# Reordering the hand-over from the chunk stage to the first feed-forward layer: weight splits, gate columns and two transposes change places

**Profile.** One profiled execution on the slowest core, in us unless ns is written; L12 is line 12 of the kernel. 1 busy time (PEld: TensorE's weight loads), 2 busy tenths in 40 slices (PEclk: granted clock), 3 DMA queues, 4 the chain that ended last, 5 costly groups with the idle time before them and its releaser, 6 DMA issues.

```text
span 472.9 us, 6554 instructions
## 1 busy us (share of the span) xinstructions
PE 464.6 (98%) x2534; PEld 407.5 (86%) x2534; DVE 176.7 (37%) x339; ACT 185.4 (39%) x348; POOL 113.3 (24%) x104
## 2 busy tenths in 40 slices
PE   8989999999999999999999999999999999999997
PEld 5878888888988888988888888888888888888886
DVE  8866353433443434334222244222232222322223
ACT  5954756362543527224433453222232222322222
POOL 4586675824031120000554442000000000000000
PEclk9999999999999999999999999999999999999999
DMA  5877755322313152000222300000010000100001
GB/s 154 243 246 228 215 155 148 112 75 74 98 51 105 44 192 98 1 0 2 96 94 94 106 36 1 0 1 0 1 56 1 0 1 0 57 1 1 0 1 55
DMA packets 18118, 33.67 MB, mean 71 GB/s; under 512 B 2385, under 2 KB 12340, under 8 KB 18088
## 3 DMA queue, kind: packets, MB, share of 16 engines
q1 hardware_dynamic: 17752, 32.25, 22.0%
q10 hardware_dynamic: 176, 0.66, 0.5%
q0 software_dynamic: 160, 0.35, 0.3%
HBM read 31.17 MB, written 2.04 MB: 70 GB/s over the span
## 4 chain that ended last, share of the span: by engine, by line
PE 94%; POOL 3%; DMA 1%; DVE 1%; issue 0%; SPq 0%; POOLq 0%; DVEq 0%
PE bank L533 54%; PE bank L550 27%; PE bank L434 4%; PE bank L459 4%; PE bank L450 1%; POOL w_lo_end L1042 1%; PE bank L485 1%; PE bank L473 1%; PE bank L515 1%; PE bank L407 1%; DMA arow<-a_lo 1%; POOL w_lo_mid L1042 1%; POOL x_n L1014 1%; POOL w_lo L1042 0%; DMA i_row<-i_in 0%; DMA vk<-vk_in 0%
## 5 line engine op out<-in xcount | busy, mean ns | idle before, releaser
L879 DVE TENSOR_TENSOR h_ff<-bank,s_ff 128x512 f32<-128x512 f32 x72 | 49.8, 692 | 191.0 <-PE bank L533 190.8
L533 PE MATMUL bank<-xt,w_hi 128*128 128x512 f32 x360 | 118.7, 395 | 0.5 <-issue 0.5
L697 ACT CAST h_hi<-h_ff 128x512 fp32r<-128x512 f32 x72 | 44.5, 618 | 135.2 <-DVE h_ff L879 132.2
L690 ACT ACTIVATE s_ff<-bank 128x512 f32<-128x512 f32 x72 | 43.1, 598 | 135.7 <-PE bank L533 135.6
L533 PE MATMUL bank<-xt,w_lo 128*128 128x512 f32 x216 | 84.5, 391 | 0.0
L533 PEld LDWEIGHTS bank<-xt,w_hi 128*128 128x128 f32 x360 | 65.7, 188 | 12.2 <-issue 0.9
L885 DVE TENSOR_TENSOR h_lo<-h_ff,h_hi 128x512 fp32r<-128x512 f32 x72 | 51.7, 718 | 54.2 <-ACT h_hi L697 54.2
L533 PE MATMUL bank<-xt,w_hi_end 128*128 128x512 f32 x180 | 59.3, 394 | 0.0
L533 PE MATMUL bank<-xt,w_hi_mid 128*128 128x512 f32 x180 | 59.3, 394 | 0.0
L533 PEld LDWEIGHTS bank<-xt,w_lo 128*128 128x128 f32 x216 | 40.6, 188 | 8.8
L550 PE MATMUL bank<-w_hi,h_hi 128*128 128x320 f32 x144 | 45.1, 313 | 0.0
(11 more groups left out here) (114 smaller groups left out, 658.2 us busy)
## 6 DMA issues: line engine op xcount, KB each, us to landing
w_raw<-w_in SPq DMA_DIRECT2D x24, 544.0 KB, 3.8
vk<-vk_in SPq DMA_DIRECT2D x12, 344.0 KB, 3.4
levels<-a_scratch SPq DMA_DIRECT2D x7, 512.0 KB
k<-kq_in SPq DMA_DIRECT2D x11, 180.0 KB
y<-rows_t SPq DMA_DIRECT2D x12, 160.0 KB, 1.9
q<-kq_in SPq DMA_DIRECT2D x10, 180.0 KB
q_blk<-kq_in SPq DMA_DIRECT2D x22, 60.0 KB
osig_b<-o_in SPq DMA_DIRECT2D x8, 160.0 KB, 3.2
```

The costliest lines, as they stand in the source:

```text
L533: mm = pe.matmul(up_bank(u, gv)[:, :], w_part(low, f, (gv * 3 + kt) * P, P), xt[:, xb * TOK + g * TG:xb * TOK + (g + 1) * TG], start=(j == ...
L690: act.activation(s_ff[u % 2][:, :], up_bank(u, 0)[:, :], ACT.Sigmoid if u < UNITS // 2 else ACT.Copy).then_inc(act_s, 1)
L697: act.copy(h_hi[u % 2][:, :], h_ff[u % 2][:, :]).then_inc(act_h, 1)
L879: dve.tensor_tensor(h_ff[u % 2][:, :], up_bank(u, 1)[:, :], s_ff[u % 2][:, :], ALU.mult).then_inc(dve_h, 1)
```

**Starting point.**

| what | value |
| --- | --- |
| time, median of 3 runs (lowest to highest) | 474.74 us (474.71 to 477.08) |
| the profiled execution: its time, its span | 474.71 us, 472.9 us |
| TensorE busy | 464.6 us, 98% |
| VectorE, ScalarE, GpSimd busy | 176.7, 185.4, 113.3 us |
| TensorE busy from 24 to 28 us, from 28 to 36 us | 4.00 of 4.00 us, 6.39 of 8.00 us |
| granted TensorE clock | 1.00 |
| `w_high` of one tile on ScalarE, `w_low` on GpSimd | 1.10 us, 2.5 us |
| `gate_cols(2)`: copy at 23.31 us, exponential at 23.42 us | 0.21 us, 0.23 us |
| `x_high` of one chunk on ScalarE, `x_low` on VectorE | 0.48 us, 0.42 + 0.29 us |
| `values(3)` on TensorE | 2.4 us, ends at 28.9 us |
| `combine(3)` on VectorE | starts at 28.91 us, ends at 30.04 us |
| `open_x` of one chunk on GpSimd | 0.32 + 0.86 us |
| issue of `load_v(3)` | at 20.22 us |

**Computes.**

```
for t in range(S):                       # per batch and head
    m_new  = max(f[t] + m, i[t])
    f_stab = exp(f[t] + m - m_new);  i_stab = exp(i[t] - m_new);  m = m_new
    C = f_stab * C + i_stab * outer(v[t], k[t])
    n = f_stab * n + i_stab * k[t]
    y[t] = sigmoid(o[t]) * (C @ q[t]) / max(|n . q[t]|, 1)
x = y as (1536, 320)
x = (sigmoid(x @ w_gate) * (x @ w_val)) @ w_out      # 320 -> 1536 -> 320
x = ((x @ w_a) * (x @ w_b)) @ w_out2                 # 320 -> 1536 -> 320
```

**Change tried.** Seven places of the four compute queues and of the load queue:

- loads (SyncE): `load_v(3)` before `load_scaled(3)`. The first waits for the values and the state product of chunk 1; `load_w(0)` comes after both.
- TensorE: the transposes of chunk 3 before its state product.
- ScalarE: `w_high(0)` from behind `x_high(1)` to the place ahead of `gate_cols(2)`; `w_high(1)`, `x_high(2)` and `x_high(3)` ahead of the exponentials of chunk 4; `w_high(2)` from unit 0 to the place ahead of it.
- VectorE: `x_low(3)` and `state_part(3)` ahead of the products of chunk 4.
- GpSimd: `w_low(0)` ahead of `open_x(2)` and `weigh_v(3)`, `open_x(3)` ahead of the decays, `w_low(2)` from unit 0 to the place ahead of it.

```diff
@@ loads (SyncE)
             load_v(2)
+            load_v(3)
             load_scaled(3)
-            load_v(3)
             load_w(0)
@@ TensorE
             scores(4, 0)
+            turn(3)
             to_state(3)
-            turn(3)
             scores(4, 1)
@@ ScalarE
             weigh(3, 0)
             weigh(3, 1)
+            w_high(0)
             gate_cols(2)
             x_high(0)
             x_high(1)
-            w_high(0)
             act.wait_ge(ld_dec, 16)
             act.activation(dec[:, :], dec[:, :], ACT.Exp).then_inc(act_dec, 1)
+            w_high(1)
+            x_high(2)
+            x_high(3)
             act.wait_ge(act_cols, 5)
             weigh(4, 0)
-            x_high(2)
             weigh(4, 1)
-            x_high(3)
-            w_high(1)
-
-            W_AT = {0: (2,), 1: (3, 4), 3: (5, 6), 4: (7, 8), 6: (9, 10), 7: (11,)}
+            w_high(2)
+
+            W_AT = {1: (3, 4), 3: (5, 6), 4: (7, 8), 6: (9, 10), 7: (11,)}
@@ VectorE
             state_part(2)
             x_low(2)
+            x_low(3)
+            state_sum(2)
+            state_part(3)
             product(4, 0)
-            state_sum(2)
-            x_low(3)
-            state_part(3)
             product(4, 1)
             state_sum(3)
@@ GpSimd
             weigh_v(2)
             scale_q(3)
+            w_low(0)
+            open_x(2)
             weigh_v(3)
-            open_x(2)
-            w_low(0)
+            open_x(3)
             pool.wait_ge(act_dec, 1)
             decay(2)
-            open_x(3)
             decay(3)
             scale_q(4)
             pool.wait_ge(act_cols, 6)
             weigh_v(4)
             w_low(1)
-
-            W_AT = {0: (2,), 1: (3, 4), 3: (5, 6), 4: (7, 8), 6: (9, 10), 7: (11,)}
+            w_low(2)
+
+            W_AT = {1: (3, 4), 3: (5, 6), 4: (7, 8), 6: (9, 10), 7: (11,)}
```

**Estimate beforehand.** TensorE, busy 98% of the span, was taken as the bound, so its idle time is nearly kernel time. The first up projection starts 2.5 us later, old gaps hidden: 474.7 + 2.5 = 477.2 us, range 475.2 to 478.8.

**Outcome.** The edit cost 1.5% of the run time.

The changed kernel takes 482.84 us (median of 4, 480.96 to 484.1) against 474.98 us of the kernel before beside it: ratio 1.0152, 95% interval 1.0105 to 1.0201. (The ratios here are estimated from the single executions; the quotient of the two medians is 1.0165.) It is slower by 7.9 us by the medians, three times the 2.5 us that were forecast.

The account below looks back on a forecast made before the run.

Parts of the forecast that it names:

- the 2.5 us that were forecast: First up projection starts near 37.3 us instead of 34.84 us; this shift was expected to stay to the end.
- the wait and its place: Before the transposes of chunk 1: tile 0 lands at 27.6 us, so they start about 30.4 us instead of 25.96 us.
- the two old gaps: TensorE idle before the first up projection, 1.09 and 0.52 us: at best 1.6 us removed, taken as hidden in the chain.
- whose gap it was: 1.09 us put before the transposes of chunk 2, waiting for GpSimd; the split of tile 0 was to leave its way.
- the speed of the chain behind the wait: Chunk 1 transposes to first up projection: values 2.9, combine 1.1, gate 1.2, transposes 0.4, copy 0.5, subtraction 0.75: 6.9 us.
- nothing is given back or lost later: After the first up projection: order nearly kept, ScalarE has slack for tile 2's cast, so the 2.5 us shift stays.
- The strongest way to a smaller loss: Tile 0 loads in 3.8 us from issue at 22.2 us, landing at 26.0 us: 0.9 us late, 475.6 us.

**Why the prediction was wrong.**

**The main cause.** The cast of weight tile 0 on ScalarE, moved ahead of the gate columns and of the copy for chunk 0, holds ScalarE until the tile lands (28.0 us). The transposes of chunk 1 wait for the subtraction on VectorE that follows this copy, so TensorE stands idle for 4.6 us, and its granted clock falls from 1.00 to 0.50 for 10 us. TensorE's own work up to the first up projection, 7.3 us of matmuls at the full clock, then takes 10.7 us. With this one line put back the changed kernel took 476.8 us instead of 482.8; with this line alone moved in the kernel before it took 481.3 us instead of 475.0.

**Right: the wait and its place.** The prediction read from the profile that the tile had landed only at 27.0 us before (issued at 20.62 us, 6.4 us to landing), and that its cast began at once, so that an earlier place in ScalarE's list could not start it earlier, only hold up what stood behind. It took a landing at 27.6 us and the transposes of chunk 1 at 30.4 us; measured were 28.0 and 30.65 us. The Trainium skill, page "PSUM — Partial Sum Buffer", section "Engine vs sequencer instructions", says that the queue of ScalarE is strictly first in, first out; the trace agrees, with a 0.2 us copy standing ready behind a cast that waits for 5.19 us.

**Right: the two old gaps are hidden, not won.** The 1.6 us of idle time in front of the first up projection were counted as absorbed by the new chain. After, TensorE has no gap between 30.65 and 41.39 us, and with the clock held at 1.00 it has one of 0.17 us in this stretch.

**Misread, without effect on the sum: whose gap it was.** The prediction put the old wait of 1.09 us in front of the transposes of chunk 2 and said that the change takes the split of tile 0 out of GpSimd's way there. The program's order and the timeline before give it to chunk 3: the transposes of chunk 2 ran at 29.85 us without a wait, and those of chunk 3 at 32.91 us.

```profile
29.85 0.49 PE L485 MATMUL bank<-consts,x_n 128*128 128x128 f32 x3
32.91 0.55 PE L485 MATMUL bank<-consts,x_n 128*128 128x128 f32 x3 [1.09 <-POOL x_n L1014]
```

For chunk 3 the split stands ahead of the output gate in both kernels; for chunk 2 the change moves the split ahead of it, into the way (the 1.70 us below).

**Wrong: the speed of the chain behind the wait.** The step that failed is the 6.9 us from the transposes of chunk 1 to the first up projection, added up from durations at the full clock. It measured 10.74 us, because TensorE ran it at 1.2 GHz until 38.6 us: the 16 value matmuls of chunk 3 took 3.34 us instead of 1.75. With 19 matmuls of no use put into the wait the clock stayed at 1.00, the same stretch took 7.30 us, and the kernel 477.58 us, close to the 477.2 us of the prediction; the first up projection started at 38.23 us instead of the 37.3 us of the sum. So the sum priced the wait nearly right and left out what a wait does to the clock.

The path had a second, smaller gap. The 6.9 us follow chunk 3 through VectorE, GpSimd and ScalarE; the matmuls that TensorE has in its list for this stretch were not added up. They are busy for 7.28 us in the kernel before, and for 7.13 of the 7.30 us with the clock held. So even at the full clock TensorE's own list filled the stretch but for 0.17 us, 0.4 us above the sum, and when the clock halves there is no idle time to take it up.

By the medians the loss of 7.9 us divides into 2.6 us that stay when the clock is held (the wait, and whatever else the change costs) and 5.3 us of clock; by the two profiled executions the clock is 3.2 us of span. Why these two figures differ is not shown: the changed kernel's executions took 480.96 to 484.1 us, the fastest and the slowest at the same mean clock of 0.989. The Trainium skill, page "TensorE: Matmul & The Clock Gate", section "What's actually happening", states that the clock is gated by how busy TensorE has recently been and has two levels, 1.2 and 2.4 GHz; the trace agrees, with 1.00 and 0.50 as its levels in longer stretches.

**Right: nothing is given back or lost later.** From the first up projection to the end it is 438.1 us in both profiles. The cast of tile 2 ahead of unit 0, the transposes of chunk 3 ahead of their state product and the new order on VectorE cost nothing measurable: with the cast of tile 0, the load order and the split of tile 0 put back and all the rest of the change kept, the kernel took 474.8 us against 475.1 us.

**Not named: two small costs inside the change.** With the cast back, 1.8 us of loss were left (476.8 against 475.0 us). In the profile they appear as a wait of 0.68 us for the scaled queries of chunk 3, whose load now goes out behind one that waits for TensorE, with a fall of the clock behind it in that execution. With the load order back too, 1.70 us of waiting for GpSimd stood before the transposes of chunk 2, since it splits tile 0 first: 476.0 us, ratio 1.0012, 0.9995 to 1.0029, which does not exclude that no loss is left at this point. With the split back as well none is (474.8 us, 0.9973 to 1.0). The single steps of this series are at the edge of what the intervals separate; its ends are clear of each other.

**The strongest way to a smaller loss** was put at a landing at 26.0 us. It did not come: in the profiles of the kernels with the cast ahead, the cast began between 27.7 and 28.4 us.

**What to carry to other kernels.**

Before work that waits for a load is moved forward in an in-order queue, compare its start with the landing of the load: if it began the moment its data came, the move buys nothing and all that it is moved ahead of now waits for the load. Price a new idle time of TensorE twice, once for the wait and once for the matmuls behind it at half clock; here the change with a wait of 4.6 us cost 7.9 us, and 2.6 us with the clock held. To tell the two apart, put independent matmuls into the wait: if the kernel gets faster with more work, the clock was the cost. For the stretch behind the wait add up TensorE's own matmuls too, and not only the chain through the other engines; the longer of the two counts.

**What the runs showed of the hardware that was not expected.**

- The clock fell 2.3 us into an idle time of TensorE (last matmul ended at 26.06 us, clock down from 28.38 us) and came back only after TensorE had worked from 30.65 to about 38.6 us without a gap, on small matmuls. In the kernel before with the cast alone moved it fell 2.0 us into one (28.67 to 30.7 us) and came back at about 41 us.
- Short waits can come before a fall too: one of 0.68 us did (clock 0.63 in the microsecond from 28 us on, then 0.50 to 35 us, in an execution of 477.73 us), and in two executions of the same kernel hardly any time was spent at the low clock (0.999 and 1.000). A wait of 1.70 us in the kernel with cast and load order back and the one of 1.09 us in the kernel before left it at 1.00 in their profiled executions. But both have other executions with a mean clock of 0.996: three of 19 of the kernel before, its slowest (476.11 to 477.61 us), and three of 10 of the other, its slowest too (476.53 to 477.44 us). What decides was not tried.
- Matmuls of zeros were enough to hold the clock: 19 of them, 4.6 us.
- The mean clock sorts the executions of most of these kernels: with the cast alone moved, 479.0 us at 0.993 and 483.21 us at 0.986. It does not sort those of the changed kernel: 480.96, 481.41, 482.0 and 484.1 us all at 0.989, and 483.68 us at 0.986. What makes up these 3 us is open. The spread of a kernel that waits is larger (479.0 to 483.21 us) than that of one whose clock holds (474.83 to 475.37 us in seven executions of the kernel before).
